# First-layer products in two groups, three then four, in 19 of 28 pairs of weight tiles

### Which function is being tuned?

```python
def reference(q, k, v, lam, ...):
    x = attention_with_decay(q, k, v, lam)            # (2, 768, 512) after the heads are joined
    xt = x.transpose(0, 2, 1)                         # first network
    h = np.maximum(xt @ w_tok1, 0.0) @ w_tok2
    u = x + h.transpose(0, 2, 1)
    x = u + np.maximum(u @ w_ch1, 0.0) @ w_ch2        # w_ch1 (512, 1536)
    X = np.fft.fft(np.fft.fft(x, axis=1), axis=2)     # second network
    u = x + np.real(X)
    mu = np.mean(u, axis=-1, keepdims=True)
    var = np.mean((u - mu) ** 2, axis=-1, keepdims=True)
    un = (u - mu) / np.sqrt(var + 1e-06)
    return u + np.maximum(un @ w_ch1, 0.0) @ w_ch2    # w_ch1 (512, 2048)
```

### What was edited?

`grouped(p)` holds for all pairs but the first of all and the first four of the second and third chain. There the order on TensorE goes from (D for `down`, of the pair before)

`D0 A11 D1 A12 D2 S2 D3 D4 S3 S1 D5 D6 A22 S4 D7 D8 D9 D10 D11`

to

`D0 A11 A12 S2 D1 D2 S3 S1 A22 S4 D3 D4 D5 D6 D7 D8 D9 D10 D11`

with the side work, where there is some, at other places among the last nine. ScalarE takes the third copy right after the first relu, and splits the first second-layer tile of weights after the last relu instead of before it. VectorE makes the second sum ahead of the low parts of the next pair's first-layer weights.

```diff
--- before.py
+++ after.py
@@ -266,6 +266,11 @@
         def transposed(target, n, half):
 
             return 2 * event(target - (1 if target > MOVED else 0), n) + half + 1
+
+        def grouped(p):
+
+            ch, j = place(p)
+            return p > 0 and not (ch in (1, 2) and j < 4)
 
         def u_count(b, t):
 
@@ -758,6 +763,8 @@
                 if p:
                     act.wait_ge(down_done, 12 * (p - 1) + 3)
                 relu_hi(h0h[:, first], snap[:, 0, :])
+                if grouped(p):
+                    snapshot(p, 2)
                 up_first_hi(p + 1)
                 if ch == 0 and 1 <= j <= 4:
                     n = j - 1
@@ -766,7 +773,8 @@
                 if not (fourier and j == 2):
                     side_hi(ch, j, 0)
                 side_hi(ch, j, 1)
-                snapshot(p, 2)
+                if not grouped(p):
+                    snapshot(p, 2)
                 if fourier and j == 1:
                     fold_hi(ch - 1, 0)
                 act.wait_ge(x_ready, 3 * p + 2)
@@ -776,7 +784,7 @@
                 act.wait_ge(prod_done, 7 * p + 6)
                 relu_hi(h1h[:, p % 2, first], bank[6][:, 0:HALF])
                 up_corner_hi(p + 1)
-                if p:
+                if p and not grouped(p):
                     down_hi(p, 0)
                 if fourier and j == 1:
                     fold_hi(ch - 1, 1)
@@ -785,6 +793,8 @@
                 if p:
                     act.wait_ge(down_done, 12 * (p - 1) + 6)
                 relu_hi(h0h[:, second], snap[:, 1, :])
+                if grouped(p):
+                    down_hi(p, 0)
                 side_hi(ch, j, 3)
                 up_second_hi(p + 1)
                 units = SIDE[ch].get(j, EMPTY)
@@ -1186,6 +1196,9 @@
                 if fourier and j == 5:
                     hidden_sum(p, 2, 2, 5)
                     ln_norm(ch - 1, 1)
+                summed = fourier and j in (1, 5)
+                if grouped(p) and not summed:
+                    hidden_sum(p, 2, 2, 5)
                 up_first_lo(p + 1)
                 if not (fourier and j == 2):
                     up_sum_lo(p + 1)
@@ -1198,7 +1211,7 @@
                 side_lo(ch, j, 1)
                 if fourier and j == 2:
                     up_sum_lo(p + 1)
-                if not (fourier and j in (1, 5)):
+                if not grouped(p) and not summed:
                     hidden_sum(p, 2, 2, 5)
                 if fourier and j == 4:
                     ln_norm(ch - 1, 0)
@@ -1610,7 +1623,8 @@
                     pe.wait_ge(block_lo, 2 * event(ch, NA) - 1)
                 bank_read(p, 6)
                 product(p, A11, B11, bank[6], True)
-                down(p - 1, 1)
+                if not grouped(p):
+                    down(p - 1, 1)
                 if p == 0:
                     pe.wait_ge(block_lo, 4)
                 elif j == 0:
@@ -1619,7 +1633,8 @@
                 product(p, A12, B21, bank[7], True)
                 if p == 0:
                     token_mix(1, 4)
-                down(p - 1, 2)
+                if not grouped(p):
+                    down(p - 1, 2)
                 pe.wait_ge(snap_ready, 3 * p + 1)
                 if p == 0:
                     pe.wait_ge(sum_lo, 1)
@@ -1629,8 +1644,8 @@
                 side(p, 0)
                 if p == 0:
                     token_mix(1, 5)
-                down(p - 1, 3)
-                down(p - 1, 4)
+                for n in (1, 2) if grouped(p) else (3, 4):
+                    down(p - 1, n)
                 side(p, 1)
                 pe.wait_ge(snap_ready, 3 * p + 2)
                 pe.wait_ge(blo_ready, p + 1)
@@ -1650,9 +1665,10 @@
                 elif j == 0:
                     pe.wait_ge(sum_lo, 2 * event(ch, NA))
                 product(p, S1, T1, bank[7], True)
-                if not behind:
-                    down(p - 1, 5)
-                down(p - 1, 6)
+                if not grouped(p):
+                    if not behind:
+                        down(p - 1, 5)
+                    down(p - 1, 6)
                 pe.wait_ge(snap_ready, 3 * p + 3)
                 pe.wait_ge(clo_ready, p + 1)
                 if p == 0:
@@ -1662,13 +1678,11 @@
                 if j == 0:
                     pe.wait_ge(block_lo, 2 * event(ch, NA))
                 product(p, S4, B22, bank[7], False)
-                down(p - 1, 7)
-                side(p, 2)
-                down(p - 1, 8)
-                side(p, 3)
-                down(p - 1, 9)
-                side(p, 4)
-                down(p - 1, 10)
+                for i, ns in enumerate(((3, 4), (5, 6), (7, 8), (9, 10)) if grouped(p) else ((7,), (8,), (9,), (10,))):
+                    for n in ns:
+                        down(p - 1, n)
+                    if i < 3:
+                        side(p, 2 + i)
                 if ch == 1 and j == 5:
                     down(p - 1, 11)
                     side(p, 5)
```

### Where does the old version spend its time?

How to read it: one execution, slowest core, us unless ns; L and a number is a source line. 1 busy time by engine, 2 the same in 40 slices (tenths; PEclk the granted TensorE clock), 3 DMA queues, 4 the chain that set the end, 5 groups by cost and what they waited for, 6 DMA issues and landing times.

```text
span 561.3 us, 9227 instructions
## 1 busy us (share of the span) xinstructions
PE 556.6 (99%) x3388; PEld 497.0 (89%) x3388; DVE 368.0 (66%) x641; ACT 252.3 (45%) x507; POOL 257.2 (46%) x285
## 2 busy tenths in 40 slices
PE   8999999999999999999999999999999999999998
PEld 6989879888998999998888889988998989888996
DVE  5975867565887985467989854679763634344324
ACT  2675335545555544335554443254444433434430
POOL 3663435443667653223677542336653333233311
PEclk9999999999999999999999999999999999999999
DMA  8970303742122212012022120120222221221142
GB/s 320 408 288 2 113 0 106 187 131 73 42 76 76 75 57 75 21 57 75 20 75 76 56 76 20 56 76 19 77 76 75 76 75 57 75 76 61 34 151 112
DMA packets 31950, 50.55 MB, mean 90 GB/s; under 512 B 2714, under 2 KB 12962, under 8 KB 31906
## 3 DMA queue, kind: packets, MB, share of 16 engines
q1 hardware_dynamic: 31312, 48.12, 26.0%
q0 software_dynamic: 448, 1.71, 1.0%
q10 hardware_dynamic: 146, 0.13, 0.1%
HBM read 45.24 MB, written 3.15 MB: 86 GB/s over the span
## 4 chain that ended last, share of the span: by engine, by line
PE 92%; DVE 4%; DMA 1%; SPq 1%; issue 1%; ACT 0%
PE banks L1279 15%; PE banks L1280 15%; PE banks L1278 15%; PE banks L1558 12%; PE banks L1560 12%; PE banks L1561 12%; PE banks L1351 2%; PE banks L1302 2%; PE banks L1339 2%; DMA qTs<-qT_dram 1%; PE banks L1327 1%; PE banks L1395 1%; PE banks L1415 1%; PE banks L1376 1%; DVE sums L825 1%; PE banks L1290 1%
## 5 line engine op out<-in xcount | busy, mean ns | idle before, releaser
L412 POOL TENSOR_TENSOR w2l<-raw,w2h 128x512 fp32r<-128x512 f32 x56 | 73.9, 1321 | 140.4 <-ACT w2h L550 140.4
L1560 PE MATMUL banks<-tl,ah 128*128 128x384 f32 x392 | 132.2, 337 | 0.0
L1558 PE MATMUL banks<-th,al 128*128 128x384 f32 x392 | 131.9, 336 | 0.4 <-DVE tl L825 0.2
L1561 PE MATMUL banks<-th,ah 128*128 128x384 f32 x392 | 132.0, 337 | 0.0
L550 ACT ACTIVATE snap<-banks 128x384 f32<-128x384 f32 x84 | 41.1, 489 | 124.9 <-PE banks L1561 124.9
L825 DVE TENSOR_TENSOR al<-raw,ah 128x512 fp32r<-128x512 f32 (+1 forms) x112 | 88.8, 812 | 4.9 <-ACT ah L550 3.7
L1154 DVE TENSOR_TENSOR snap<-banks,snap 128x384 f32<-128x384 f32 x84 | 46.3, 551 | 59.7 <-PE banks L1561 59.6
L1558 PEld LDWEIGHTS banks<-th,al 128*128 128x128 f32 x392 | 73.6, 188 | 8.2 <-issue 1.0
L1560 PEld LDWEIGHTS banks<-tl,ah 128*128 128x128 f32 x392 | 73.5, 188 | 6.1
L1561 PEld LDWEIGHTS banks<-th,ah 128*128 128x128 f32 x392 | 73.6, 188 | 0.0
L412 POOL TENSOR_TENSOR raw<-raw 128x256 f32<-128x256 f32 x84 | 69.7, 845 | 2.2
(11 more groups left out here) (187 smaller groups left out, 909.3 us busy)
## 6 DMA issues: line engine op xcount, KB each, us to landing
raw<-w1b_dram SPq DMA_DIRECT2D x16, 512.0 KB, 3.3
raw<-w2b_dram SPq DMA_DIRECT2D x32, 256.0 KB, 3.1
raw<-w2a_dram SPq DMA_DIRECT2D x24, 256.0 KB, 2.9
kTs<-kT_dram SPq DMA_DIRECT2D x8, 384.0 KB, 8.5
qTs<-qT_dram SPq DMA_DIRECT2D x8, 384.0 KB, 9.2
vns<-vn_dram SPq DMA_DIRECT2D x8, 384.0 KB, 8.8
kns<-kn_dram SPq DMA_DIRECT2D x8, 384.0 KB, 9.5
raw<-w1a_dram SPq DMA_DIRECT2D x6, 512.0 KB, 3.5
```

The costliest lines, as they stand in the source:

```text
L412: return nc.gpsimd.tensor_tensor(o, i0, i1, ALU.subtract)
L1558: mm(o[:, 0:HALF], al[:, a, cols], th[b][:, t, k, :], start=start and k == 0, stop=False, skip_group_check=True)
L1560: mm(o[:, 0:HALF], ah[:, a, cols], tl[b][:, t, k, :], start=False, stop=False, skip_group_check=True)
L1561: last = mm(o[:, 0:HALF], ah[:, a, cols], th[b][:, t, k, :], start=False, stop=(k == 1), skip_group_check=True)
```

### How fast was the old version?

| | |
|---|---|
| time, median of three runs | 562.81 us |
| span of the profiled execution | 561.3 us |
| TensorE matmul busy | 556.6 us (99%) |
| VectorE busy | 368.0 us (66%) |
| GpSimd busy | 257.2 us (46%) |
| ScalarE busy | 252.3 us (45%) |
| TensorE in the chain that ended last | 92% |
| matmuls of `product` (384 columns) | 1176, mean 337 ns |
| matmuls of `down` (512 columns) | about 1000, mean 389 to 394 ns |
| granted TensorE clock | full in every slice |

### What happened to the run time?

Change in run time: +0.24%.

| | before | after |
|---|---|---|
| time, median (7 runs each) | 562.77 us (562.44 to 564.29) | 564.73 us (564.01 to 565.18) |
| ratio to before | | 1.0024, interval 1.0014 to 1.0034 |
| profiled execution: time, span | not listed, 561.3 us | 564.86 us, 563.1 us |
| first product of pair 0 to first product of pair 27 | 452.72 us | 454.16 us |
| TensorE in the chain that ended last | 92% | 89% |

The account below looks back on a forecast made before the run. TensorE was taken to bound the kernel, with no matmul, copy or byte removed; about 0.11 us per pair times 19 pairs, 2.1 us off the 562.77 us before, gave 560.8 us, range 560.0 to 562.3.

Parts of the forecast that it names:

- What a boundary between the two kinds of matmul costs: TensorE, grouped runs: three lone first-layer products gain 0.03 us each, two lone second-layer ones 0.015; about 0.11 us per pair.
- Three waits with one product of cover: Third, sixth and seventh first-layer products: copy or sum covered by one product, 1.04 us, leaving about 0.3 us free.
- The way to the other side: Copy, signal and weight load need 1.15 us: three waits stall 0.1 us in 19 pairs, 566.4 us; slower by over 0.2%: 0.09.
- Times 19: All grouped pairs: the gain of about 0.11 us per pair, multiplied by 19 pairs, gives 2.1 us.
- The list of waits that get shorter cover: Three first-layer waits on TensorE: third product for first's copy, sixth for fourth's copy, seventh for VectorE's sum.
- The later splitting of second-layer weights keeps about 2 us: Second-layer weights, split later in the pair: claimed to keep about 2 us free.

### Why was the prediction wrong?

**The main cause.** The change won 0.11 us in each plain pair (one that carries nothing but the two layers), as forecast, and lost 2.76 us in five pairs in which VectorE has other work. In four of them (10, 11, 16, 17) transposes that stand among the last second-layer products came earlier and waited for VectorE to free their bank, 0.26 us in pairs 10 and 16 and 0.83 or 0.84 us in 11 and 17. In the fifth (20) the next pair's first second-layer product waited 1.29 us for weights. With both stalls repaired, by three statements moved on VectorE alone and TensorE's new order kept, the kernel took 560.65 us against 564.73 us. The three are the addition of the first output tile in pair 20, moved behind the third sum, and two subtractions for the next pair's weights, moved behind the work that the transposes wait for. That 560.65 is so near the forecast of 560.8 us is partly luck: the four pairs with transposes and layer norm won 0.90 us, and the prediction's sum has 0.44 for them.

**What a boundary between the two kinds of matmul costs: right.** The prediction read from lone and doubled runs that three lone first-layer products lose 0.03 us each and two lone second-layer ones 0.015 each, 0.11 us per pair. Eleven plain pairs went from 15.65 to 15.54 us.

**Three waits with one product of cover: right in all pairs but one.** The prediction put copy and sum at 0.69 and 0.76 us against 1.04 us of cover. In the pair whose rows it used no product began late, with 0.36 and 0.28 us to spare. The sum held if the two engines are idle when asked, and in pair 1 ScalarE was not: it split weights for 0.83 us first, the third product began 0.09 us late and the matmul after it another 0.11, since a weight load follows the wait, as the prediction feared. That took the pair's gain. The way to the other side that the prediction named, 0.1 us in each of three waits in all 19 pairs, was not the way it went: it would have shown in every pair.

**Times 19: wrong, this is the step that failed.** The gain was measured on a pair of the last chain that carries nothing but the two layers, and multiplied by all grouped pairs, five of which carry more. The list of waits that get shorter cover held only the waits of the first-layer products. It left out the transposes. In the kernel before they were due 12.22 us after the start of pair 17, at 389.17, and VectorE freed their bank at 389.18; they were just in time, and the summary of TensorE's waits, by which only gaps are seen, does not list them. All seven products ahead of the second-layer ones let the transposes be due 10.09 us into the pair, 2.1 us earlier, while VectorE, which worked through layer norm, splits and subtractions without a pause of over 0.04 us, freed the bank only 1.4 us earlier (10.86 instead of 12.23 us). The difference, with 0.06 us from the end of VectorE's work to the start of the transposes, is the 0.83 us wait. VectorE's order, and not only the amount of its work, made it so: with 1.02 us of subtractions, not needed until the next pair, put behind the two that free the bank, all four waits were gone, and the four pairs took less than in the kernel before. VectorE can't take what is ready out of turn: in the changed kernel the high part for the second `h1l` was done at 386.05 and that `h1l` began at 388.01, behind the layer norm, the two subtractions and the first `h1l`. The Trainium skill says the same in "PSUM — Partial Sum Buffer", section "Engine vs sequencer instructions": the queues of ScalarE, VectorE and GpSimd are strict FIFO.

**"The later splitting of second-layer weights keeps about 2 us": too much everywhere, and wrong in pair 20.** In plain pairs of the changed kernel the low part is ready 13.45 us after the start of the pair and needed at 14.86, so the cover is 1.4 us; the prediction showed no row for its 2. It also took a pair in which the relu ahead of the split is on time. In pair 20, the first of the last chain, VectorE adds the outputs of the chain before, and the first addition waits for the seventh second-layer product. That product had stood in the middle of the first-layer ones and now comes behind all of them. VectorE waited 2.76 us there; the third sum, the relu, the split and GpSimd's low part followed each other late. The low part was ready at 16.05 us, 2.6 us later than in a plain pair; that used up the cover of 1.4 us and made the stall of 1.29. The pair took 16.91 us; with the addition moved behind the sum it took 15.55, with the split moved ahead of the relu 15.54. The stall needed both. The prediction's change of ScalarE's order was looked at for its own time and not for what it now stands behind.

**The size.** 1.34 us won and 2.76 us lost, with 0.02 us elsewhere, make 1.44 us more up to the first product of the last pair; behind it 0.12 us were won. The medians differ by 1.96 us. The rest lies within the scatter of the start of the kernel, ahead of all that was changed (82.17 to 83.27 us over the profiles), and of the runs (562.33 to 564.47 us in 29 runs of the kernel before).

### What carries over to other kernels?

Where one engine is busy for 99% of the time, moving its work to an earlier place makes the deadlines of its suppliers earlier too: list every wait of that engine by stage, not only those next to the edit, and multiply a gain only over stages of the same kind. Where the profile shows no wait, the data can still be only just in time (0.01 us after it was due, here); for each, compare when the data is ready with when it is needed, counted from the start of the stage, in the kernel before. When a reordering stalls, look in the supplier's queue for work that nobody needs yet, and judge such a move only together with the reordering: the two subtractions moved on VectorE won 2.4 us beside the new order (454.16 to 451.77 us from the first product of pair 0 to that of pair 27) and lost 4.8 us beside the old one (452.72 to 457.53).

### What did the runs show of the hardware?

The same subtraction on VectorE, 768 columns of `al`, took 0.94 us alone and 2.04 us while GpSimd subtracted, in the changed kernel:

```profile
361.28 0.94 DVE L835 TENSOR_TENSOR al<-raw,ah 128x768 fp32r<-128x768 f32 x1
```
```profile
376.37 3.42 POOL L417 TENSOR_TENSOR tl<-sums,th 128x512 fp32r<-128x512 f32 x2 [1.23 <-ACT th L555]
...
376.61 2.04 DVE L835 TENSOR_TENSOR al<-raw,ah 128x768 fp32r<-128x768 f32 x1
```

Both engines read two operands from SBUF here. There are 28 such subtractions in the trace. Eleven took 0.94 to 0.96 us, also the three in which a GpSimd instruction began after them. The other 17 began while a subtraction of GpSimd was running: the nine that found 0.60 or 0.61 us of it left took 1.42 or 1.43 us, the eight that found 1.22 or 1.23 us left took 2.04 or 2.05. Each time that is the time left plus the 0.96 us alone, less 0.14, which fits a wait for the end of the whole instruction; sharing at half speed would have taken about 1.6 us instead of 2.04 (an estimate from the same numbers). The Trainium skill, "SBUF — State Buffer", section "SBUF: two separate sides", calls the pair of ports that VectorE and GpSimd share an exclusive lock, for which the later one waits, and the trace agrees, though no run here took the GpSimd instruction away. The subtraction shown stands in the queue that the transposes of pair 17 waited for. In the kernel before eight of the 28 took 2.04 or 2.05 us as well, so it is not what the change made worse, and what it cost there was not tried.

A change from 512-column to 384-column matmuls and back cost about 0.04 us in the stream: three runs of 384-column matmuls fewer made a pair 0.11 us shorter. In a long run the starts of 384-column matmuls lie 0.173 us apart; the six of a lone product lay 0.171, 0.175, 0.177, 0.185, 0.176 and 0.182 us from start to next start. What makes some of them later was not tried.
